# VectorE's sums of g moved one product ahead of their split, x of the next group summed and split beside the last two products, and layer 1's production of w in other slots

## What was changed

In the down unit of layer 2, `sum_g` of products 6, 7 and 4 now stands behind the split of the product before, part by part, where it stood ahead of its own product's split. VectorE's `sum_x` moves from product 5 to product 7 and `lo_x` from product 3 to product 4; ScalarE's `round_x` moves to product 4 and behind it. In layer 1 the slots in which ScalarE rounds new weights change, eight of each batch's products begin at chunk 0 in place of chunk 7 of the even tile, and every batch but the first starts one product earlier; SyncE's queue stores them in other places.

```diff
--- before.py
+++ after.py
@@ -66,6 +66,8 @@
     NSLOT = 9
     NNEW = 3
     WB = 18
+    EVEN_W = (0, 2, 4, 9, 10, 11, 14, 15)
+    ODD_W = (0, 2, 3, 4, 7, 8, 10, 11, 14, 15)
     NRAW = 2 * NPAIR
     NWQ = NRAW * NM
 
@@ -313,6 +315,9 @@
             js = slice((j - 1) * KH, j * KH) if raw < NPAIR else slice(j - 1, KC, 2)
             return w_raw[:, js, (i - 1) * P:i * P]
 
+        def w_first(b):
+            return 0 if b == 1 else (b - 1) * WB - 1
+
         def whole_w(m):
             return w_sum[:, m % NNEW, 1]
 
@@ -375,13 +380,12 @@
 
             def make_w(b, first, end):
 
-                for m in range((b - 1) * WB + first, (b - 1) * WB + end):
+                for m in range(w_first(b) + first, min(w_first(b) + end, w_first(b + 1), NWQ)):
                     if m % NM == NM - 2 and m // NM + 1 < NRAW:
                         load_w_raw(m // NM + 1)
-                    if 0 <= m < NWQ:
-                        sp.wait_ge(w_lo_ready, m + 1)
-                        sp.dma_start(w_products[m], w_new[:, m % NNEW].rearrange("p a k f -> p (a k f)").bitcast(F32)
-                                     ).then_inc(w_stored[m % NNEW], 16)
+                    sp.wait_ge(w_lo_ready, m + 1)
+                    sp.dma_start(w_products[m], w_new[:, m % NNEW].rearrange("p a k f -> p (a k f)").bitcast(F32)
+                                 ).then_inc(w_stored[m % NNEW], 16)
 
             def load_w(m):
 
@@ -466,27 +470,33 @@
             load_w_in(1, 0)
             load_w_raw(0)
             for b in range(B - 1):
+                if b >= 1:
+                    make_w(b, 0, 1)
                 load_w_in(b + 1, 1)
                 if b >= 1:
                     store_y1(2 * b - 1)
+                    make_w(b, 1, 2)
                 for r in range(NR):
                     if b + 2 < B:
                         load_kp(b + 2, r)
                     if b >= 1:
+                        if r == 0:
+                            make_w(b, 2, 3)
                         regroup_a1(NR * (b + 1) + r)
                 if b >= 1:
-                    make_w(b, 0, 8)
+                    make_w(b, 3, 8)
                 if b + 2 < B:
                     for r in range(NR):
                         load_v(b + 2, r)
-                    load_q(b + 2, 0)
                 if b >= 1:
                     make_w(b, 8, 9)
+                if b + 2 < B:
+                    load_q(b + 2, 0)
                 store_y1(2 * b)
+                if b >= 1:
+                    make_w(b, 9, 12)
                 if b + 2 < B:
                     load_q(b + 2, 1)
-                if b >= 1:
-                    make_w(b, 9, 12)
                 load_w_in(b + 1, 2)
                 if b >= 1:
                     make_w(b, 12, 14)
@@ -499,7 +509,7 @@
                     make_w(b, 16, WB)
             store_y1(NT1 - 3)
             load_x(0)
-            make_w(B - 1, 0, NWQ - (B - 2) * WB)
+            make_w(B - 1, 0, NWQ - w_first(B - 1))
             store_y1(NT1 - 2)
             for m in range(NSLOT):
                 load_w(m)
@@ -875,8 +885,6 @@
                 nc.scalar.copy(x_hi[:, i, :, 0:width(q)], raw_x(q, product)).then_inc(x_hi_ready, 1)
 
             def round_w(m):
-                if m >= NWQ:
-                    return
                 raw, product = m // NM, MADE[m % NM]
                 if product in SUMS:
                     act.wait_ge(w_sum_ready, len(SUMS) * raw + SUMS.index(product) + 1)
@@ -985,10 +993,11 @@
                             copy_m(u, 5)
                         elif k == UP - 1 and ORDER[i] == 3:
                             copy_m(u, 6)
-                        if q + 1 < NQ and i == 3:
+                        if q + 1 < NQ and i == 6:
                             round_x(q + 1, k)
-                        elif q + 1 < NQ and i == 5 and k < NM - UP:
-                            round_x(q + 1, UP + k)
+                if q + 1 < NQ:
+                    for i in range(UP, NM):
+                        round_x(q + 1, i)
 
             def before_chunk(T, c):
                 b = T // 2
@@ -1023,24 +1032,24 @@
                 elif T == NT1 - 2:
                     if c >= 12:
                         round_x(0, c - 12)
-                    elif 3 <= c < 7:
-                        round_w((B - 2) * WB + c - 3)
+                    elif 2 <= c < 2 + NWQ - w_first(B - 1):
+                        round_w(w_first(B - 1) + c - 2)
                 elif T == NT1 - 1:
                     if c in (0, 2, 3):
                         round_x(0, 4 + (c + 1) // 2)
                 elif T % 2 == 0:
                     if c == 3 or c == 5:
                         exp1(NR * (b + 1) + (c - 3) // 2)
-                    elif c in (7, 8, 9, 10, 11, 12, 14, 15):
-                        round_w((b - 1) * WB + (7, 8, 9, 10, 11, 12, 14, 15).index(c))
+                    if c in EVEN_W:
+                        round_w(w_first(b) + EVEN_W.index(c))
                 else:
                     if c == 6:
                         exp2(NR * (b + 2))
                         exp2(NR * (b + 2) + 1)
                     elif c == 12 or c == 13:
                         round_a2(NR * (b + 2) + c - 12)
-                    if b >= 1 and c in (0, 2, 3, 4, 7, 8, 10, 11, 14, 15):
-                        round_w((b - 1) * WB + 8 + (0, 2, 3, 4, 7, 8, 10, 11, 14, 15).index(c))
+                    if b >= 1 and c in ODD_W and w_first(b) + 8 + ODD_W.index(c) < w_first(b + 1):
+                        round_w(w_first(b) + 8 + ODD_W.index(c))
 
             exp1(0)
             drain_a1T(0)
@@ -1251,14 +1260,15 @@
                 for i in range(1, NM):
                     product = ORDER[i]
                     for k in range(UP):
-                        if product == 6 or product == 7 or product == 4:
-                            sum_g(q, product, k)
                         if k == UP - 1 and (product == 5 or product == 7 or product == 4):
                             add(u, ORDER[i - 1])
                         lo_g2(q, i, k)
-                        if q + 1 < NQ and i == 2:
+
+                        if 2 <= i <= 4:
+                            sum_g(q, (6, 7, 4)[i - 2], k)
+                        elif q + 1 < NQ and i == 5:
                             sum_x(q + 1, k)
-                        elif q + 1 < NQ and i == 4:
+                        elif q + 1 < NQ and i == 6:
                             lo_x(q + 1, k)
                 if q + 1 < NQ:
                     for i in range(UP, NM):
```

## What the kernel has to compute

```python
p_packed = sm_attn(p, k, v)            # 32 packed rows attend to 576 keys
out = sm_attn(q, p_packed, p_packed)   # 576 queries attend to the 32 rows
x = out.transpose(0, 2, 1, 3).reshape(4608, 512)
h = x @ w1_in                          # layer 1: 512 -> 2048
x = (h * np.tanh(softplus(h))) @ w1_out  # 2048 -> 512
h = x @ w2_in                          # layer 2: 512 -> 2048
y = (h - np.tanh(h)) @ w2_out          # 2048 -> 512
```

## The kernel as it stood

| | |
|---|---|
| median of 3 executions | 1488.5 us (1484.06 to 1488.52) |
| the profiled execution's own time | 1489.17 us |
| its span in the profile | 1487.1 us |
| mean granted clock of TensorE | 0.98 of full |
| busy: PE, PEld | 1418.1 us (95%), 1241.7 us (83%) |
| busy: DVE, ACT, POOL | 781.3 us (53%), 730.3 us (49%), 136.4 us (9%) |
| DMA | 289.79 MB, mean 195 GB/s |

### One profiled run, no edit

How to read it: one execution, slowest core, us unless ns; L and a number is a source line. 1 busy time by engine, 2 the same in 40 slices (tenths; PEclk the granted TensorE clock), 3 DMA queues, 4 the chain that set the end, 5 groups by cost and what they waited for, 6 DMA issues and landing times.

```text
span 1487.1 us, 25547 instructions
## 1 busy us (share of the span) xinstructions
PE 1418.1 (95%) x9668; PEld 1241.7 (83%) x9668; DVE 781.3 (53%) x1187; ACT 730.3 (49%) x1372; POOL 136.4 (9%) x182
## 2 busy tenths in 40 slices
PE   5999999999989999999999989999899979999897
PEld 3899898898889989999988867888688868888797
DVE  4643352533525344354256675667565684667465
ACT  4646464565636556465354443445344533444353
POOL 0000312213222131311000000000000000000000
PEclk9999999999999999999999998999999999999999
DMA  6744554656447464432266866677576757677697
GB/s 233 286 160 131 193 194 124 232 148 232 162 132 242 141 218 159 133 136 94 81 199 193 265 187 182 194 249 208 161 208 200 257 155 214 196 221 220 215 369 272
DMA packets 194233, 289.79 MB, mean 195 GB/s; under 512 B 43840, under 2 KB 71232, under 8 KB 194112
## 3 DMA queue, kind: packets, MB, share of 16 engines
q1 hardware_dynamic: 194112, 288.16, 61.1%
HBM read 236.32 MB, written 51.77 MB: 194 GB/s over the span
## 4 chain that ended last, share of the span: by engine, by line
PE 74%; DVE 10%; ACT 6%; DMA 4%; issue 4%; SPq 3%; POOL 0%; ACTq 0%; DVEq 0%; POOLq 0%
PE y_ps L743 7%; PE y_ps L741 7%; PE y_ps L742 7%; PE y_ps L791 6%; PE y_ps L793 6%; PE y_ps L792 6%; PE h_ps L791 6%; PE h_ps L793 6%; PE h_ps L792 6%; PE h_ps L724 4%; PE h_ps L726 4%; PE h_ps L725 4%; DVE g_ring L1228 3%; ACT g_ring L956 3%; PE at_ps L653 2%
## 5 line engine op out<-in xcount | busy, mean ns | idle before, releaser
L1187 DVE TENSOR_TENSOR g_lo<-g_all,g_hi 128x288 fp32r<-128x288 f32 x256 | 123.9, 484 | 374.5 <-ACT g_hi L907 373.2
L741 PE MATMUL y_ps<-g_hi,w_out_hi 128*128 128x288 f32 x1024 | 303.8, 297 | 0.0
L743 PE MATMUL y_ps<-g_hi,w_out_lo 128*128 128x288 f32 x1024 | 303.2, 296 | 0.0
L742 PE MATMUL y_ps<-g_lo,w_out_hi 128*128 128x288 f32 x1024 | 303.1, 296 | 0.0
L901 ACT ACTIVATE g_all<-h_ps 128x288 f32<-128x288 f32 x256 | 105.5, 412 | 217.1 <-PE h_ps L726 216.6
L741 PEld LDWEIGHTS y_ps<-g_hi,w_out_hi 128*128 128x128 f32 x1024 | 193.9, 189 | 0.0
L742 PEld LDWEIGHTS y_ps<-g_lo,w_out_hi 128*128 128x128 f32 x1024 | 193.8, 189 | 0.0
L743 PEld LDWEIGHTS y_ps<-g_hi,w_out_lo 128*128 128x128 f32 x1024 | 193.7, 189 | 0.0
L724 PE MATMUL h_ps<-a_hi,up_hi 128*128 128x288 f32 x512 | 159.8, 312 | 12.4 <-ACT g_all L901 7.7
L725 PE MATMUL h_ps<-a_lo,up_hi 128*128 128x288 f32 x512 | 152.3, 297 | 0.0
L726 PE MATMUL h_ps<-a_hi,up_lo 128*128 128x288 f32 x512 | 152.3, 297 | 0.0
(11 more groups left out here) (131 smaller groups left out, 2693.3 us busy)
## 6 DMA issues: line engine op xcount, KB each, us to landing
w_ring<-w_products SPq DMA_DIRECT2D x560, 256.0 KB, 2.9
w_in_raw<-in_moe_w_in SPq DMA_DIRECT2D x32, 1024.0 KB, 5.2
w_products<-w_new SPq DMA_DIRECT2D x112, 256.0 KB, 2.3
v_nat<-in_v SPq DMA_DIRECT2D x16, 640.0 KB, 5.9
kT<-in_k SPq DMA_DIRECT2D x16, 576.0 KB, 4.2
qT<-in_q SPq DMA_DIRECT2D x16, 576.0 KB, 6.0
x_layer<-y_sb SPq DMA_DIRECT2D x64, 144.0 KB, 3.3
w_raw<-in_moe_w_out SPq DMA_DIRECT2D x16, 512.0 KB, 4.0
```

The lines of the kernel that those rows point to most:

```text
L741: nc.tensor.matmul(y_ps[j][:, 0:HT], w_out_hi[:, c, js], gh, start=c == 0, stop=False)
L742: nc.tensor.matmul(y_ps[j][:, 0:HT], w_out_hi[:, c, js], gl, start=False, stop=False)
L743: last = nc.tensor.matmul(y_ps[j][:, 0:HT], w_out_lo[:, c, js], gh, start=False, stop=c == FC - 1)
L1187: nc.vector.tensor_tensor(g_lo1[:, n % 4, :], g_all1[:, n % 2, :], g_hi1[:, n % 4, :].bitcast(F32), ALU.subtract).then_inc(g_lo_ready, 1)
```

## On the chip

The edit saved 4.7% of the run time.

| | before | after |
|---|---|---|
| median | 1487.9 us (1484.06 to 1488.52) | 1417.4 us (1415.36 to 1417.97) |
| ratio | | 0.9529, 95% interval 0.9509 to 0.9548 |
| the profiled execution's own time, its span | 1489.17, 1487.1 us | 1416.84, 1414.7 us |
| mean granted clock | 0.98 | 0.998 |
| first matmul of layer 2 | 738.2 us | 715.4 us |

The two spans differ by 72.4 us: 49.6 in layer 2, 22.8 ahead of it. Of these 22.8 us some 3 are chance: the last transposition of tile 0's attention starts at 66.6 us in place of 69.9, in code that the change does not touch, and over the profiled executions of the eight kernels of this document that start lies anywhere from 66.5 to 70.9 us.

What follows compares the result with a forecast made beforehand. TensorE was taken to bound both layers; gains of 46 us in layer 2 and 8 us in layer 1 made 54 us, so 1488.5 - 54 = 1434.5 us, range 1426 to 1452.

Steps and rivals of the forecast that it cites:

- VectorE's serial chain in layer 2: Layer 2 down unit, products 6, 7, 4: sum, 1.11 us wait, split take 3.48 us a part against TensorE's 2.7.
- the 30.8 us of waits: Layer 2, five group ends: TensorE's waits for the late addition of product 7, 30.8 us, expected to go.
- Layer 2's sum of 46 us: Layer 2's whole predicted gain, 46 us: 30.8 us of waits and 12 of clock regained, about 3 lost to split waits.
- 3 of waits for the split: Layer 2: small waits of TensorE for the split, expected to add about 3 us.
- The clock's share in layer 2: Layer 2, after each group's wait: 12 matmuls took 5.26 us in place of 2.7; 2.5 us a group, 12 in all.
- x of the next group is in time though it is handled later: Layer 2: x is summed later but ready before the next unit's second product; ScalarE has time for its rounding.
- I count 8 us with the clock's share, and leave the other short waits: Layer 1: new slots leave more time between raw weights' load and first use; gain 8 us, other short waits left out.
- the 7.7 us: Layer 1, two places: TensorE waited 7.7 us for an activation behind a rounding of w whose raw weights came late.
- The strongest way to the other side: New w slots and early stores hold SyncE's queue, x's late rounding holds group starts: cost 60 us, 1494; slower given 0.03.

## Looking back

### Why the prediction was wrong

The kernel went from 1487.9 to 1417.4 us. The main cause is in layer 2: with the sums of g behind the split of the product before, ScalarE's rounding no longer stands inside VectorE's serial chain, VectorE keeps TensorE's pace, and TensorE no longer waits for the addition of product 7 at the end of each group. That part alone gave 48.2 us. The rest, 21.8 us alone, is layer 1, where ScalarE hardly stands in front of a rounding of new weights w any more (5.0 us in place of 50.3). The forecast was 1434.5 us (1426 to 1452), right in direction, near in layer 2, and wrong in layer 1: its term there was 8 us.

- **VectorE's serial chain in layer 2.** The prediction said that sum, 1.11 us of waiting for the rounding, and split take 3.48 us a part against TensorE's 2.7, and that the addition comes late behind them. Right: after, the period is 2.72 us and the 30.8 us of waits are 0.5 us. With the sums of g put back alone the period was 4.61 us (x's work was behind each split) and the kernel took 1478.0 us, 60.6 us more.
- **Layer 2's sum of 46 us** (30.8 of waits, 3 of waits for the split, 12 of clock). Nearly right: the part alone gave 48.2 us, and the traces show 49.6. The term that was too small is the 3 us: the view lists nine waits for the split, 4.5 us in all, and each hides more. In the second group the parts started 3.5 us apart (1036.37, 1039.89, 1043.36, 1046.85 us) where TensorE needs 2.7, and only 0.5 us of each step is listed as a wait; nine steps of 0.76 us make 7 us. With these, 30.8 + 7 + 12 comes to 50 us. The Trainium skill (Perfetto Trace Analysis, Tensor Engine Instruction) says that the end of a matmul in a profile is estimated; this trace agrees, since 512-column matmuls are shown as 0.39 us long but start 0.227 us apart, so that about the first 0.16 us of a real gap after one stays hidden.
- **The clock's share in layer 2.** Right: after a 6.43 us wait twelve matmuls took 5.26 us, 2.5 us more than at the full clock; over the whole of layer 2 the 1 us slices give 12.5 us; and with the waits gone the stretches of 100 us from 800 to 1400 us show a clock of 1.00. The Trainium skill (TensorE: Matmul & The Clock Gate, "Wait — 56ns, not 53.3ns?") gives 426.7 ns from start to start for 512 columns at 1.2 GHz and 215.7 ns at 2.4 GHz. The trace agrees at the low level (0.427 us) and not at the high one (0.226 us, from 443 matmuls in 100 us); here the measurement decides.
- **x of the next group is in time though it is handled later.** Right, and more: with x put back to its old place the kernel took 1418.4 us, so beside the earlier sums of g this part of the change gave nothing measurable. VectorE may lag within the four parts of the ring as long as it has caught up by the addition of product 7. With the sums in their old place x's late place even cost 13 us (1478.0 against 1464.9 us).
- **Layer 1: "I count 8 us with the clock's share, and leave the other short waits".** This is the step that failed: the prediction took the 7.7 us that the waits' view names by the activation as the whole of what ScalarE's roundings cost, left the other short waits at nothing without following them back, and had no more than 0.3 us of its 8 for the clock. The term measured 21.8 us. Its cause for the 7.7 us, raw weights that come late in the DMA queue, was right: their loads stood in SyncE's queue directly behind the regrouping of a1 (422.95 us behind 421.09). But ScalarE waited 50.3 us in all ahead of roundings of w, 24.2 of them for GpSimd's sums. In three batches these sums had no free buffer, since the stores stood behind the same regrouping, and ScalarE waited 5.8 to 6.1 us; that reached TensorE under another name, as a wait for a drained `packed`, by the chain ScalarE late, g late, VectorE's drain late (4.5 us with a fourth such wait, which followed a late load). So 12.2 us were waits behind ScalarE's roundings of w, not 7.7.

    The clock makes most of the rest. It was low in 20 slices of 1 us behind three of these waits (0.66, 0.57 and 0.51 over the stretches around 161, 252 and 429 us); multiplied by TensorE's busy time in each slice, so that idle time is not counted twice, that is 6.6 us. 12.2 + 6.6 = 18.8 us, of the 19.5 that the two traces show in layer 1 behind the start-up; the part alone measured 21.8 us, with 19 to 24 by its interval. The start-up, 3.3 us of the difference in the profiled spans, is chance.
- **The cause in layer 1 is the even tile's slots and queue places.** With the first eight roundings of the even tile back in their late chunks, and their stores and the loads of raw w back behind the regrouping, the kernel took 1441.4 us and ScalarE's waits were back, at 59.9 us. With only the start one product earlier and the odd tile's order in the queue undone it took 1419.6 us. Whether the slots, the stores or the loads of raw w matter more was not separated.
- **The strongest way to the other side** (the early stores hold SyncE's queue, ScalarE blocks for 8 us in each of six batches, 1494 us) did not happen: ScalarE's waits fell to 5.0 us. A ScalarE that blocks behind SyncE's queue was a fault of the kernel before.

The Trainium skill (TensorE: Matmul & The Clock Gate, "Architectural detail: the array is 16× 32×32, not 1× 128×128") calls ScalarE's and VectorE's queues strict FIFOs (first in, first out); the trace of the kernel before agrees for ScalarE, which stood 9.88 us in front of a rounding and then ran at once the activation for which TensorE had been waiting 5.30 us (the rounding started at 427.85 us, the activation at 428.16).

### What to carry to other kernels

Where one engine's program alternates A, wait for another engine, B, put the next step's A behind this step's B: the work stays the same and the other engine's time is hidden (here 1.11 us of waiting a part, and 48 us of the kernel). And before sizing a wait, follow it back to the engine that stood still first: waits with different names (an activation here, a drained tile there) can have one origin, and their sum, with the clock's loss behind each, is what a cure gives. An optional job in an in-order engine (here the rounding of new weights in slots of layer 1) needs its buffer's release early in whatever queue releases it.

### What the runs showed of the hardware that was not expected

A short wait can cost as much again in clock, and the same wait may not. In the kernel before, TensorE waited 1.38 us at 159.33 us and 1.39 us at 341.46 us, both behind the same 80 matmuls of 64 columns and six of layer 1 (busy time by stretch: us, PE, PEld, DVE, ACT, POOL, clock, DMA):

```profile
159.00:162.00 3.00, 2.67 (x12) 2.55 (x13) 1.92 (x6) 1.15 (x3) 2.66 (x4) 0.63 0.49 180
341.00:344.00 3.00, 2.54 (x18) 2.42 (x19) 1.30 (x6) 1.15 (x3) 2.07 (x3) 1.00 0.32 102
```

After the first, matmuls of 288 columns started 0.24 us apart instead of 0.13, at 1.2 GHz; after the second the granted clock stayed at 1.00, or 2.4 GHz. It also stayed there after 1.29 us of waiting in the same place at 523.74 us, and after 1.53 us at 156.78 us in the kernel with the even tile of layer 1 undone. What decided between them no run here shows.
